# A new order of each engine's work in an attention pass, with two products moved to GpSimd

**Trace summary.** The page is one execution under the profiler, slowest core; times in us unless marked ns, Lnnn a source line. Parts: engine busy times, 40 slices in busy tenths (PEclk is TensorE's granted clock), DMA queues, the critical chain, the costliest instruction groups (busy, mean ns, idle before and its releaser), DMA issues. The chain is left out here.

```text
span 1090.0 us, 18087 instructions
## 1 busy us (share of the span) xinstructions
PE 918.7 (84%) x6192; PEld 750.4 (69%) x6193; DVE 288.3 (26%) x510; ACT 305.9 (28%) x488; POOL 248.3 (23%) x315
## 2 busy tenths in 40 slices
PE   2576979787879379999999999929479999999993
PEld 1365868676869268787878787815367878787872
DVE  5647474848463520000000000000700000000000
ACT  6566565746533101111111111103011111111110
POOL 6243232323200012222222121200021212121211
PEclk9876888988889679999999999969689999999997
DMA  9313343432122521341432344116023111111110
GB/s 277 79 50 101 88 108 90 116 88 54 44 50 60 201 82 58 130 146 36 145 141 71 120 146 145 40 61 233 0 69 118 36 36 36 35 36 36 38 34 21
DMA packets 116869, 94.20 MB, mean 86 GB/s; under 512 B 92332, under 2 KB 106708, under 8 KB 116816
## 3 DMA queue, kind: packets, MB, share of 16 engines
q1 hardware_dynamic: 109584, 72.42, 22.2%
q0 software_dynamic: 7232, 21.05, 6.0%
HBM read 79.29 MB, written 15.34 MB: 87 GB/s over the span
## 5 line engine op out<-in xcount | busy, mean ns | idle before, releaser
L1364 PE MATMUL e_ps_h<-e_x_t,all_w 128*128 128x128 f32 x2592 | 302.9, 277 | 0.0
L1364 PEld LDWEIGHTS e_ps_h<-e_x_t,all_w 128*128 128x128 f32 x2592 | 298.1, 194 | 0.8 <-issue 0.8
L1373 PE MATMUL e_ps_y<-all_w,e_h 128*128 128x384 f32 x864 | 287.6, 486 | 0.0
L1373 PEld LDWEIGHTS e_ps_y<-all_w,e_h 128*128 128x128 f32 x864 | 160.0, 190 | 100.1
L1337 DVE TENSOR_SCALAR e_y<-e_ps_y,all_gate 128x384 f32<-128x384 f32 x54 | 33.4, 618 | 574.4 <-PE e_ps_y L1373 574.4
L1324 ACT ACTIVATE e_h<-e_ps_h 128x512 f32<-128x512 f32 x108 | 64.5, 597 | 236.5 <-PE e_ps_h L1364 236.5
L1314 ACT COPY e_x_t<-e_ps_x 128x384 f32<-128x384 f32 x56 | 26.8, 478 | 310.0 <-PE e_ps_x L1352 310.0
L1293 POOL DMA_INDIRECT x_dram<-e_y,e_to x29 | 30.0, 1036 | 225.2 <-DVE e_y L1337 225.2
L726 PE MATMUL at_ps_s<-at_q_t,at_k_t 96*128 96x128 f32 x384 | 61.7, 314 | 14.9 <-DVE at_scores L594 14.9
L1279 POOL DMA_INDIRECT e_x<-x_dram,e_of x59 | 62.8, 1065 | 49.5 <-POOL e_of L1276 49.5
L1293 POOL DMA_INDIRECT out_dram<-e_y,e_to x25 | 25.9, 1037 | 192.2 <-DVE e_y L1337 192.2
(11 more groups left out here) (183 smaller groups left out, 942.9 us busy)
## 6 DMA issues: line engine op xcount, KB each, us to landing
all_w<-in_moe_w_dram SPq DMA_DIRECT2D x22, 1536.0 KB, 10.0
at_re<-in_a_re_dram SPq DMA_DIRECT2D x12, 384.0 KB, 3.4
at_im<-in_a_im_dram SPq DMA_DIRECT2D x12, 384.0 KB, 4.2
at_q<-in_q_dram SPq DMA_DIRECT2D x12, 384.0 KB, 4.9
at_k<-in_k_dram SPq DMA_DIRECT2D x12, 384.0 KB, 5.0
at_vb<-in_v_dram SPq DMA_DIRECT2D x24, 192.0 KB, 3.4
at_vs<-in_v_dram SPq DMA_DIRECT2D x48, 96.0 KB, 3.1
x_dram<-at_x SPq DMA_DIRECT2D x48, 96.0 KB, 2.2
```

What stands on the lines that cost most here:

```text
L1364: last = nc.tensor.matmul(ps_h[f // FB][:, f % FB * P:(f % FB + 1) * P], w1_sb[:, b, c, f * P:(f + 1) * P], x_t[:, j % 2, c], start=(c == ...
L1373: last = nc.tensor.matmul(ps_y[j % 2][:, 0:DO], h[:, f], w2_sb[:, b, f], start=(f == 0), stop=(f == FC - 1))
```

**Starting point.**

- time, median of 3 (lowest to highest): 1095.37 us (1093.47 to 1097.88)
- the profiled execution: time, span: 1091.8 us, 1090.0 us
- TensorE busy, share of the span: 918.7 us, 84%
- VectorE, ScalarE, GpSimd busy: 288.3, 305.9, 248.3 us
- mean granted TensorE clock: 0.913 of full
- TensorE busy and its clock in the stretch 60 to 100 us: 27.94 of 40 us, 0.72
- the same, 260 to 300 us: 33.83 of 40 us, 0.83
- the same, 420 to 460 us (first expert layer): 40.00 of 40 us, 1.00

**Computes.**

```python
mag = np.sqrt(a_re * a_re + a_im * a_im)
scale = np.minimum(mag, 0.999) / (mag + 1e-06)
a_re_n, a_im_n = (a_re * scale, a_im * scale)
for t in range(S):
    ar, ai = (a_re_n[:, :, t, :, None], a_im_n[:, :, t, :, None])
    new_re = ar * S_re - ai * S_im
    new_im = ar * S_im + ai * S_re
    kv = np.einsum('bhd,bhe->bhde', k[:, :, t], v[:, :, t])
    S_re, S_im = (new_re + kv, new_im)
    y[:, :, t] = np.einsum('bhd,bhde->bhe', q[:, :, t], S_re)
# x = y as (3072, 384); then twice: gate, best of 8 experts, relu(x @ w1[e]) @ w2[e], times the gate
```

**Modification.** The preparation of the first two units (tiles 0 and 1, `FIRST`, and 2 and 3, `SECOND`) is laid out before the loop: all of part A of both, and the angles of both. In the loop, part A is done in odd iterations and part B in even ones, and the two tiles of a unit are spread over different places. The products of k and q with the growth factors go from VectorE to GpSimd. ScalarE copies Y before the second sine or the growths; TensorE does a decay sum behind each of the answers. The constants for the routing are made after the loop. Core of the diff:

```diff
+                def pair_a(m): return (m + 3, m + 4) if m % 2 and m + 4 < N else ()
+                def pair_b(m): return (m + 2, m + 3) if m % 2 == 0 and m + 3 < N else ()
 # GpSimd
+                def scale_k(n):
+                    pool.wait_ge(qk_loaded[r], n // RING * 32 + 32)
+                    pool.wait_ge(grown, n + 1)
+                    nc.gpsimd.tensor_tensor(k_sb[:, r], k_sb[:, r], k_hat[:, r, :, :, 1], ALU.mult)\
+                        .then_inc(k_scaled, 1)
...
+                for part in (sum_squares, add_real, add_decay, make_tangent):
+                    for n in FIRST: part(n)
+                for n in SECOND: sum_squares(n)
+                make_step(1); scale_k(0); scale_q(0)
+                for part in (add_real, add_decay, make_tangent):
+                    for n in SECOND: part(n)
+                scale_k(1); scale_q(1); make_step(2)
 # ScalarE
-                    if only_b:
-                        squares(next unit); sine(both)
-                    if m >= 0: copy_y(m, 1)
...
+                each((log_square, magnitude, inverse, log_eps, log_den, inv_den), FIRST)
+                each((squares,), SECOND)
+                for n in FIRST: grow(n); decay_of(n)
+                nc.scalar.preload_act_table_set("trig_and_small")
+                each((arc,), FIRST)
+                nc.scalar.preload_act_table_set("natural_log_exp_and_others")
+                each((log_square, magnitude, inverse, log_eps, log_den, inv_den), SECOND)
+                for n in SECOND: grow(n); decay_of(n)
+                nc.scalar.preload_act_table_set("trig_and_small")
+                each((arc,), SECOND)
+                each((sine,), FIRST)
+                copy_hats(-1, 0, 8)
+                for m in range(N):
+                    if b:
+                        if m > 0: load the trig table; each((arc,), b)
+                        each((squares,), pair_a(m + 1))
+                    each((log_square, magnitude, inverse), a); copy_hats(m, 0, 1)
+                    each((log_eps,), a); copy_hats(m, 1, 2)
+                    each((log_den,), a); copy_hats(m, 2, 3)
+                    each((inv_den,), a); copy_hats(m, 3, 4)
+                    each((sine,), b[:1]); copy_y(m, 0); copy_hats(m, 4, 6)
+                    each((grow,), a[:1]); each((sine,), b[1:]); copy_y(m, 1); copy_hats(m, 6, 8)
+                    each((grow,), a[1:]); each((decay_of,), a)
 # VectorE, in the loop
+                    if m > 0:
+                        each((add_turn,), b); each((make_hats,), pair_b(m - 1)[1:])
+                    update(m); each((phases,), b); copy_x(m - 1, 1); mask(m, 0, both halves)
+                    each((clip,), a); each((round_off, keep_part, make_abs), b[:1]); each((make_decay,), a)
+                    mask(m, 1, both halves)
+                    each((exponents,), a[:1]); each((round_off, keep_part, make_abs), b[1:])
+                    each((make_hats,), b[:1]); copy_x(m, 0); each((exponents,), a[1:])
 # TensorE, in the loop
+                    add_states(m); each(sum_phase, b); turn_back(m - 1, 1)
                     scores and turns, interleaved
-                    sum_decay(both)
                     answer(m, 0); turns(4, 6)
+                    each(sum_decay, a[:1])
                     answer(m, 1); turns(6, 8)
-                    sum_steps(both)
                     turn_back(m, 0)
+                    each(sum_decay, a[1:]); each(sum_steps, a)
```

More of the change, by code:

```diff
@@ L65, in attention_stage, with pair_a, pair_b @@
     E = w_gate.shape[1]
[L66 to L73, removed]
-    s_turn, t_turn = {}, {}
[L76 to L81, removed]
-            s_turn["decay", n] = len(s_turn)
[L83 to L87, removed]
+    FIRST = (0, 1)
+    SECOND = (2, 3)
+    def pair_a(m):
+        return (m + 3, m + 4) if m % 2 and m + 4 < N else ()
+    def pair_b(m):
+        return (m + 2, m + 3) if m % 2 == 0 and m + 3 < N else ()
+    s_turn, t_turn = {}, {}
+    for n in FIRST:
+        s_turn["decay", n] = len(s_turn)
+    for n in FIRST:
+        s_turn["phase", n] = len(s_turn)
+    for n in SECOND:
+        s_turn["decay", n] = len(s_turn)
+    for n in FIRST + SECOND:
+        t_turn["step", n] = len(t_turn)
+    for f in range(2 * HP):
+        t_turn["hat", 0, f] = len(t_turn)
+    for m in range(N):
+        for n in pair_b(m):
+            s_turn["phase", n] = len(s_turn)
+        for c in range(2):
+            for half in range(2):
+                s_turn["scores", m, c, half] = len(s_turn)
+        for n in pair_a(m):
+            s_turn["decay", n] = len(s_turn)
         if m + 1 < N:
@@ L90, in attention_stage @@
                 t_turn["hat", m + 1, f] = len(t_turn)
-        if m >= 0:
-            for n in unit(WORK_A[m]) if m in WORK_A else ():
-                t_turn["step", n] = len(t_turn)
+        for n in pair_a(m):
+            t_turn["step", n] = len(t_turn)
     def states_until(n):
@@ L129, in attention_stage @@
         causal = t_.sb("causal", [P, 2, HALF])
-        other = y_t[:, 0, 0]
+        other, later = y_t[:, 0, 0], y_t[:, 0, 1]
         halves = t_.sb("halves", [P, 2])
@@ L189, in attention_stage @@
         logit_made = t_.sem("logit_made")
-        MADE = 13
-        REST = 8
+        MADE = 16
+        REST = 4
         def flat(ap):
@@ L254, in _ @@
                     sp.dma_start(spread[h * HALF:h * HALF + D, :, R:PAIR_W], gate_rows[h]).then_inc(gate_loaded, 16)
-                for m in range(-1, N):
+                for m in range(N):
+                    if m >= 1 and m + 1 < N:
+                        load_v(m + 1)
                     if m >= 1:
                         store(m - 1, 1)
[L258 to L266, removed]
+                    for n in FIRST if m == 0 else pair_b(m - 1)[1:]:
+                        if n + RING < N:
+                            load_a(n + RING)
+                            load_qk(n + RING)
+                    store(m, 0)
+                    for n in pair_b(m)[:1]:
+                        if n + RING < N:
+                            load_a(n + RING)
+                            load_qk(n + RING)
                 store(N - 1, 1)
@@ L299, in make_step, with scale_q @@
                         .then_inc(step_made, 1)
+                def scale_k(n):
+                    r = n % RING
+                    pool.wait_ge(qk_loaded[r], n // RING * 32 + 32)
+                    pool.wait_ge(grown, n + 1)
+                    nc.gpsimd.tensor_tensor(k_sb[:, r], k_sb[:, r], k_hat[:, r, :, :, 1], ALU.mult)\
+                        .then_inc(k_scaled, 1)
+                def scale_q(n):
+                    r = n % RING
+                    pool.wait_ge(shrunk, n + 1)
+                    nc.gpsimd.tensor_tensor(q_sb[:, r], q_sb[:, r], q_hat[:, r, :, :, 1], ALU.mult)\
+                        .then_inc(q_scaled, 1)
                 nc.gpsimd.memset(half_pi[:], math.pi / 2).then_inc(made, 1)
@@ L304, in _ @@
                 nc.gpsimd.memset(other, -1.0).then_inc(made, 1)
+                nc.gpsimd.memset(later, 1.0).then_inc(made, 1)
                 nc.gpsimd.memset(prefix[:], INV_PI).then_inc(made, 1)
@@ L309, in _ @@
                 nc.gpsimd.memset(spread[:], 0.0).then_inc(made, 1)
-                pool.wait_ge(made, 9)
+                pool.wait_ge(made, 10)
                 nc.gpsimd.affine_select(out=suffix[:], in_=suffix[:], compare_op=ALU.is_gt, fill=0.0, base=0,
@@ L318, in _ @@
                                         fill=1.0, base=0, pattern=[[-1, P]], channel_multiplier=1).then_inc(made, 1)
-                for n in unit(0):
+                nc.gpsimd.affine_select(out=causal[:], in_=causal[:], compare_op=ALU.is_ge, fill=0.0, base=0,
+                                        pattern=[[1, 2], [2, HALF]], channel_multiplier=-2).then_inc(made, 1)
+                nc.gpsimd.affine_select(out=later, in_=later, compare_op=ALU.is_ge, fill=0.0, base=P - 1,
+                                        pattern=[[1, 2], [2, HALF]], channel_multiplier=-2).then_inc(made, 1)
+                for part in (sum_squares, add_real, add_decay, make_tangent):
+                    for n in FIRST:
+                        part(n)
+                for n in SECOND:
                     sum_squares(n)
+                make_step(1)
+                scale_k(0)
+                scale_q(0)
                 for part in (add_real, add_decay, make_tangent):
-                    for n in unit(0):
+                    for n in SECOND:
                         part(n)
-                pool.wait_ge(moved, 2)
-                nc.gpsimd.memset(other, 1.0).then_inc(rest, 1)
+                scale_k(1)
+                scale_q(1)
+                make_step(2)
+                for m in range(N):
+                    for part in (add_real, add_decay, make_tangent):
+                        for n in pair_a(m):
+                            part(n)
+                    for n in pair_a(m):
+                        if n % G:
```

(188 more changed lines are left out.)

**Predicted.** No single attention-pass engine is full; instruction order among TensorE, ScalarE and VectorE decides who waits. Start, first iterations and loop sum as 1095 + 18 - 27 - 21 = 1065 us; predicted 1066 us, range 1045 to 1092.

**Effect.** The kernel now needs 4.9% less time.

| | before | after |
|---|---|---|
| time, median (lowest to highest) | 1096.45 us (1093.47 to 1097.88), 4 runs | 1043.49 us (1038.0 to 1046.12), 4 runs |
| ratio to before, 95% interval | | 0.9514 [0.9468, 0.9559] |
| span of the profiled execution | 1090.0 us | 1040.4 us |
| VectorE, GpSimd busy | 288.3, 248.3 us | 277.9, 288.6 us |
| mean granted TensorE clock | 0.913 | 0.928 |

A forecast was written before the change was run, and what follows sets the result against it.

The forecast's parts named there:

- The start, 18 us later: Before the loop: part A of tiles 2 and 3 put ahead lengthens the start, iteration 0 opening at about 71 us, 18 later.
- Iterations 0 and 1, 27 us back: First two iterations: with the doubled work gone ahead, about 23 us each instead of 35.5 and 38.1, 27 back.
- The loop, 2.3 us a tile: Iterations 2 to 11: fewer waits take 2.3 us off a tile's 24.7 us, 21 us in all.
- two listed waits: Attention pass: scores wait 14.9 us for masks, the transpose back 12.4 us for the copy of Y.
- The sentence that the clock should rise: Loop: with fewer pauses the granted clock, 0.83 from 260 to 300 us, should rise; no separate time given.
- Both causes are moved: Y ahead of the second sine, the masks ahead of most of the preparation: Loop: moving Y and the masks ahead addresses both waits, as part of the 2.3 us a tile.
- VectorE loses two passes a tile, and GpSimd has room: Loop: VectorE is relieved of two passes a tile, which GpSimd can take; part of the 2.3 us a tile.
- The rival: a start that costs 35 us and new waits of 1 us a tile: Start and loop: longer start chain plus new phase and step sum waits eat the loop's gain, 1105 us; chance of slower 0.10.

**Why the prediction was right on the direction and the start, and too small on the loop.**

The forecast was 1066 us with a range of 1045 to 1092; the time was 1043.5, 1.5 us under the range.

**Main cause of the outcome.** Iterations 1, 3, 5 and 7 took 143.3 us before and 86.9 after: 56.3 us, where the attention pass as a whole gained 50 (the start and all other iterations together lost 6). In these four TensorE idled 39.6 us before, in iterations 2, 4, 6 and 8 not at all. The change took 33.7 us of that idle time away, and 22.7 us of busy time with it, as the granted clock of these iterations rose from between 0.72 and 0.90 to between 0.93 and 1.00.

Two things in the engines' lists held up TensorE. One is part B of the even iteration, which ran over into the odd one: late sines with the copy of Y behind them (10.7 us of waits in the four), hat products ahead of the masks on VectorE (10.3 us; in iteration 3 the masks came 13.4 us after the opening, 6.9 after the change), and in iteration 1 the hats themselves (5.7 us). The other is part A on TensorE: the step sums ahead of the transpose back waited for ScalarE's copies of the hats (7.3 us), and the decay sums ahead of the answers, which hang on the iteration's own logarithms, for their input (5.2 us).

With part B back in its old order the four took 27.3 us more and the kernel 1065.3 us; with only the hats made in one block again 30.9 us more and 1081.3 us. With part A back they took 31.3 us more and the kernel 1071.4 us; with only TensorE's list of part A back 25.9 us more and 1085.9 us. With both parts, and the two products on VectorE, it was 50.8 us more and 1087.2 us. What part A's new order on ScalarE and VectorE does by itself was not run.

**The start, 18 us later.** Right in size: 20.4 us (52.65 to 73.01). Its terms were not timed one by one.

**Iterations 0 and 1, 27 us back.** They gave 73.6 - 40.5 = 33.1 us, 6 more than forecast. In iteration 0 the cause was as forecast, the doubled work gone ahead; iteration 1 was an odd one and had the rest of its gain from the loop's order: with only the start changed, iteration 0 took 16.5 us but iteration 1 still 34.6.

**The loop, 2.3 us a tile.** This is the step that failed: it was (222.3 - 185.1) / 9 = 4.1 us a tile. I took the mean of 24.7 us for the state of every tile, where iterations of 35 and of 19 us alternated, and sized the gain by two listed waits, for the masks and for the copy of Y. The sentence that the clock should rise had no microseconds beside it, and the clock was half of the gain: over iterations 2 to 10 TensorE idled 19.2 us less, 2.1 a tile, and was busy 18.1 us less for as many products, 2.0 a tile, as the granted clock went from 0.89 to 0.96. That the idle part came near the forecast is in part luck: 10.7 us of waits for the decay and step sums, which it did not list, went as well, and 9.2 us of new waits for the angle sum came.

On the clock the Trainium skill, "TensorE: Matmul & The Clock Gate", Part 1, states that it has two levels, 1.2 and 2.4 GHz, set by how busy the engine was. The trace agrees: before, the 32 state products took 4.0 to 4.5 us in iterations 2, 4, 6 and 8, each behind an iteration with pauses, and 2.88 us in the others, and in iteration 3 eight score products took 1.06 us at one place and 1.91 at another.

**Both causes are moved: Y ahead of the second sine, the masks ahead of most of the preparation.** The two waits fell as forecast, but not by these moves. In the changed list too the second copy of Y stands behind the second sine (only the first sine went ahead of the first copy), and the first masks stood ahead of their own iteration's preparation before as well. What went is the rest of part B from the iteration before: with the angles put back late the wait for Y was there again, 1.8 to 2.4 us in an odd iteration; with only the hats in one block there was none, and TensorE waited 6.3 to 7.5 us for the masks.

**VectorE loses two passes a tile, and GpSimd has room.** This was counted as a gain and was a loss. With the products back on VectorE and all else changed the kernel took 1031.7 us, 12 us less. GpSimd had the time, but its products stop VectorE's sum of the two angles (1742 ns in the loop, 559 with the products on VectorE), and in the even iterations TensorE waits for that sum 9.2 us in all, 0.3 with the products on VectorE.

**The rival: a start that costs 35 us and new waits of 1 us a tile.** The start cost 20. The new waits came, by the phase sums, and made the four even iterations 10.3 us longer; more than five times that was gained in the odd ones. Its sum does not come to the 1105 us stated: with the gain of the loop gone it is 1095 + 35 - 27 = 1103 us, and waits of 1 us a tile do not eat a gain of 2.3.

**What to carry to other kernels.**

When iterations differ by their work, measure each by the start of the same instruction before sizing anything; a mean hides the one that is long. Then look at which engine's leftovers of the last iteration stand ahead of what this one needs first, and spread them; the engines' lists have to be moved together, since the old order on TensorE alone cost 42 us under the new order elsewhere. Before work is moved to an engine with room, see what runs beside it at the new time.

**What the runs showed of the hardware.**

Three GpSimd products in a row held VectorE's two-input sum back until the last had ended, and not only the one under way. Timeline of iteration 8 after:

```profile
242.96 1.80 POOL L318 TENSOR_TENSOR at_q<-at_q,at_q_hat 128x768 f32<-128x768 f32 x1
243.03 6.12 DVE L555 TENSOR_TENSOR at_tot_t<-at_im 128x384 f32<-128x384 f32 x2 [3.93 <-ACT at_im L443]
244.72 1.79 POOL L312 TENSOR_TENSOR at_k<-at_k,at_k_hat 128x768 f32<-128x768 f32 x1
246.48 1.79 POOL L318 TENSOR_TENSOR at_q<-at_q,at_q_hat 128x768 f32<-128x768 f32 x1
...
248.75 1.65 PE L764 MATMUL at_ps_s<-at_tot_t,at_every 128*128 128x384 f32 x2 [5.39 <-DVE at_tot_t L555]
```

The first of two sums starts 0.07 us behind a GpSimd product and is done only after that product and the two behind it (248.3): it took 5.66 us, the shortest of its kind 0.54. Iterations 2, 4 and 6 show the same with one product, 2.5 us for the two sums. The Trainium skill, "SBUF — State Buffer", Who interferes with whom, states that a VectorE instruction with two SBUF inputs contends with a GpSimd instruction that reads SBUF. The same page of the Trainium skill, SBUF: two separate sides, states that whichever of the two starts first gets the shared ports for its whole instruction, and that the other fully blocks. The trace agrees for one product.

That a waiting sum did not get in between back-to-back products goes beyond what that page of the Trainium skill states. It is seen in iteration 8 of three more kernels of this case that have four such products there: the sum took 5.67 us with the hats in one block, 5.64 with TensorE's list of part A as before and 5.49 with all of part A as before. It is no rule for every pair. With the hats in one block, a hat product began at 146.91 under the first of two GpSimd sums (from 146.45), and these rows follow:

```profile
148.63 2.52 POOL L287 TENSOR_TENSOR at_wb<-at_wb,at_re 128x768 f32<-128x768 f32 x1
...
149.41 2.56 DVE L593 TENSOR_TENSOR at_q_hat<-at_q,at_re 128x768 f32<-128x768 f32 x1
```

The hat product ended at 149.49, 0.86 us after the second GpSimd sum began, and a hat product that waits for nothing takes 0.95 us: here VectorE seems to have got in between. What decides which of the two happens, no run shows.
